# Expert windows of 224 columns, the second product feature-major into sorted on-chip columns, and gates applied before the experts

### Which function is being tuned?

```python
# 1: attention; B,H,S,D = 2,8,768,64
for t in range(S):
    state = gamma * state + einsum('bhd,bhe->bhde', k[:, :, t], v[:, :, t])
    y[:, :, t] = scale * einsum('bhd,bhde->bhe', q[:, :, t], state)
# 2: experts; 1536 tokens of 512 features, E=8, F=1024, capacity = 384
expert_idx = argmax(x @ w_gate); gate_w = softmax(x @ w_gate)[expert_idx]
# tokens beyond an expert's capacity are dropped and give zeros
h = maximum(disp @ w1, 0); y = h @ w2        # per expert
out[i] = gate_w[i] * y[expert_idx[i], pos[i]]
# 3: dense; w_in 512x2048, w_out 2048x512
h = x @ w_in
g = (a0 + a1*h + a2*h**2 + a3*h**3) / (1 + |b0|*|h| + |b1|*h**2 + 1e-6)
return g @ w_out
```

### What was edited?

Each expert takes 224 slots (128 and 96) in place of 256. The second product of an expert is made feature-major by `two`, of 448 and 224 columns, and a copy on ScalarE and a sum on VectorE put it into `xs`, an on-chip array of features by tokens, at a column read from a table (the tokens sorted by expert; a window may run past its expert's tokens, and the next expert's window then overwrites these columns). Stage three reads blocks of 512 columns of `xs` directly; the second HBM buffer, its gathers, the scaling and the turns of stage three are gone. The gates are computed tile by tile in stage one and multiply the rows there. All output rows, also the last block's, are scattered by an indirect DMA. The raw weight buffers, and with them the moments at which `w_out` is loaded and split, are laid out anew: one quarter of `w_out` is split before stage three and three in its first block (before: three and one). Where an expert holds more than 224 tokens, the whole of stage two is done again in 16 windows.

```diff
-    NMAIN = 2
-    NSPILL = ST - NMAIN
+    ROWS = (P, 3 * P // 4)
+    NMAIN = len(ROWS)
+    W = sum(ROWS)
...
+            e.wait_ge(s_gt, 2 * t + 2)
+            gate = gate_all[:, t:t + 1]
-            e.activation(xt[t % 2][:, :], rows_bank(t)[:, :], ACT.Copy).then_inc(s_x, 1)
+            e.activation(xt[t % 2][:, :], rows_bank(t)[:, :], ACT.Copy, scale=gate).then_inc(s_x, 1)
...
+        def act_gate(t):
+            e.wait_ge(s_pick, 3 * t + 1)
+            e.activation(ex[:, :], lg_all[:, t, :], ACT.Exp, scale=-1.0, bias=mx_all[:, t:t + 1]).then_inc(s_ex, 1)
+        def dve_gate(t):
+            e.wait_ge(s_ex, t + 1)
+            e.tensor_reduce(gsum_all[:, t:t + 1], ex[:, :], AX.X, ALU.add).then_inc(s_gs, 1)
+            e.tensor_scalar(gsum_all[:, t:t + 1], gsum_all[:, t:t + 1], 1e-9, None, ALU.add).then_inc(s_gt, 1)
+            e.reciprocal(gate_all[:, t:t + 1], gsum_all[:, t:t + 1]).then_inc(s_gt, 1)
...
-        def pe_down(r, i, par, between=lambda: None):
+        def pe_down(r, i, par, more, between=lambda: None):
-            for s in range(r.nt):
-                wait(e, r.ys, (i * 2 + (par - 1)) * r.nt + (s + 1))
+            wait(e, r.ys, (i * 2 + (par - 1)) * KD + 2)
+            for m in range(KD):
+                if m == 2:
+                    if more:
+                        e.wait_ge(r.xL, (i * 2 + (par + 2)) * NMAIN)
                 for kf in range(KF):
-                    if s == 0 and kf % 2 == 0:
+                    if m == 0 and kf % 2 == 0:
                         e.wait_ge(r.hL, lows(i, par, kf // 2))
-                    last = three(bank[YB + s][:, :], hH[:, kf, toks], hL[:, kf, toks], T1[:, 0, cols], T1[:, 1, cols],
-                                 kf == 0, kf == KF - 1)
+                    last = two(down_pair[m // 2][:, m % 2, :], T1[:, 0, cols], T1[:, 1, cols], hHL[:, :, kf, :],
+                               kf == 0, kf == KF - 1)
...
-        def act_y(r, i, par, s):
-            e.activation(ysb[:, s, :], bank[YB + s][:, :], ACT.Copy).then_inc(r.ys, 1)
-            e.dma_start(dst, ysb[:, s, :].rearrange("p (o n) -> p o n", o=1)).then_inc(r.yst, 16)
+        def act_yt(r, i, par, m, n):
+            e.activation(yt[b][:, lo:lo + n, :], down_pair[b][:, lo:lo + n, W:2 * W], ACT.Copy).then_inc(r.yl, n)
+        def dve_y(r, i, par, m, n, start):
+            e.tensor_tensor(xs[:, m:m + n, bass.ds(start, W)], down_pair[b][:, lo:lo + n, 0:W], yt[b][:, lo:lo + n, :],
+                            ALU.add).then_inc(r.ys, n)
+        def dve_start(r, i, par):
+            return e.value_load(window[0:1, bass.ds(x, 1), w], min_val=0, max_val=NTOK)
...
-            with e.If(n > NMAIN * P):
+            with e.If(n > W):
...
-        OREADY = 3
+        OREADY = 1
...
-        def pe_x2_ready(r):
-        def pool_gather(bk, s):
-        def act_gx(bk, s):
-        def pe_x2(bk, s):
+        def act_x2H_ready(r, kk):
+            e.wait_ge(main.ys, KD * (E - 1) + kk + 1)
+            e.activation(x2H[0][:, kk, :], xs[:, kk, block_cols(0)], ACT.Copy).then_inc(r.x2H, 1)
+        def dve_x2L_ready(r, kk):
+            e.tensor_tensor(xsL[:, kk, block_cols(0)], xs[:, kk, block_cols(0)], x2H[0][:, kk, :].bitcast(F32),
+                            ALU.subtract).then_inc(r.x2L, 1)
...
-            sp_o(NB - 1)
+            for s in range(TB):
+                pool_o(NB - 1, s)
```

More of the change, by code:

```diff
@@ L102, in build_program @@
         row_no = sb(ctx, "row_no", [P, NT])
+        less = sb(ctx, "less", [P, E, E])
+        starts, ends, steps = (sb(ctx, n, [P, ST]) for n in ("starts", "ends", "steps"))
         crowd = sb(ctx, "crowd", [P, 1], I32)
@@ L115, in build_program @@
         T1 = sb(ctx, "T1", [P, 2, KF * DM], F32R)
[L116 to L124, removed]
+        loads = ExitStack()
+        raws = [sb(loads, f"raw{i}", [P, 2, KD * FE]) for i in range(2)]
+        loads.close()
+        outer = ExitStack()
+        w_out_raw = sb(outer, "w_out_raw", [P, FT * DM])
+        outer.close()
+        woL = sb(ctx, "woL", [P, FT * DM], F32R)
+        woH = sb(ctx, "woH", [P, FT * DM], F32R)
+        late_rows = ExitStack()
+        xt = [sb(late_rows, f"xt{i}", [P, DM]) for i in range(2)]
+        fit = [sb(late_rows, f"fit{i}", [P, W], F32R) for i in range(LAST)]
+        mine = [sb(late_rows, f"mine{i}", [P, 1]) for i in range(LAST)]
+        slot_no = sb(late_rows, "slot_no", [P, W])
+        xtH = [sb(late_rows, f"xtH{i}", [P, DM], F32R) for i in range(LAST)]
+        xtL = [sb(late_rows, f"xtL{i}", [P, DM], F32R) for i in range(LAST)]
+        late_rows.close()
+        sums = ExitStack()
+        xs = sb(sums, "xs", [P, KD, COLS])
+        sums.close()
+        xsL = sb(ctx, "xsL", [P, KD, COLS], F32R)
         early = ExitStack()
-        raw1 = sb(early, "raw1", [P, 2, KD * FE])
         att = ExitStack()
@@ L162, in build_program @@
-        hL = sb(early, "hL", [P, KF, NMAIN * P], F32R)
-        ysb = sb(early, "ysb", [P, NMAIN, DM])
+        xHL = sb(early, "xHL", [P, 2, KD, W], F32R)
+        xH, xL = xHL[:, 0, :, :], xHL[:, 1, :, :]
+        hs = [sb(early, f"hs{i}", [P, 2, W]) for i in range(2)]
+        yt = [sb(early, f"yt{i}", [P, 2, W]) for i in range(2)]
+        hHL = sb(early, "hHL", [P, 2, KF, W], F32R)
+        hH, hL = hHL[:, 0, :, :], hHL[:, 1, :, :]
+        spare = ExitStack()
+        w_in_raw = sb(spare, "w_in_raw", [P, KD * FE])
@@ new lines, in build_program @@
+        spare.close()
+        xd = sb(early, "xd", [P, NMAIN, DM])
+        state = [sb(early, f"state{i}", [P, HP, D]) for i in range(2)]
+        wg = sb(early, "wg", [P, KD, QG])
+        lgT = sb(early, "lgT", [P, P])
+        lg_all = sb(early, "lg_all", [P, NT, E])
+        ex = sb(early, "ex", [P, E])
+        hot_all = sb(early, "hot_all", [P, NT, E], BF16)
+        hot_by = sb(early, "hot_by", [P, NT, E])
+        pairs = sb(early, "pairs", [P, E, E])
+        tok = [sb(early, f"tok{i}", [P, E, ST], F16) for i in range(2)]
@@ L182, in build_program @@
         up_pair = [up_low, up_high]
-        bank = [up_low[:, 0, :], up_low[:, 1, :]] + middle + [yrows[:, 0, :], yrows[:, 1, :], up_high[:, 0, :], up_high[:, 1, :]]
+        down_pair = [middle, yrows]
+        bank = [pair[:, b, :] for pair in (up_low, middle, yrows, up_high) for b in range(2)]
         def cc(name):
@@ L219, in dve_const @@
             e.memset(cum[:, :], 0.0).then_inc(s_zm, 1)
+            a = 0
+            for c in range(ST):
+                n = min(ROWS[c % NMAIN], capacity - a)
+                for table, number in ((starts, a), (ends, a + n), (steps, n)):
+                    e.memset(table[:, c:c + 1], float(number)).then_inc(s_zm, 1)
+                a += n
+        TABLES_ZM = 3 + 3 * ST
         def dve_early_tables(e):
@@ L418, in pe_x_stored @@
             for kk in parts:
-                for s in range(NMAIN):
-                    last = e.matmul(x_bank(kk)[:, s * P:(s + 1) * P], xd[:, s, kk * P:(kk + 1) * P], ident,
+                for s, n in enumerate(ROWS):
+                    a = s * P
+                    last = e.matmul(x_bank(kk)[:, a:a + n], xd[0:n, s, kk * P:(kk + 1) * P], ident[0:n, 0:n],
                                     is_transpose=True, start=False, stop=False, skip_group_check=True)
@@ new lines, in dve_windows, with before_sum @@
+        def dve_windows():
+            e = nc.vector
+            def before_sum(out_, numbers, n):
+                e.wait_ge(s_win, n)
+                e.tensor_tensor(pairs[:, :, :], less[:, :, :], numbers[:, None, :].to_broadcast([P, E, E]),
+                                ALU.mult).then_inc(s_win, 1)
+                e.wait_ge(s_win, n + 1)
+                e.tensor_reduce(out_[:, :], pairs[:, :, :], AX.X, ALU.add).then_inc(s_win, 1)
+            e.wait_ge(s_flag, 2)
+            e.tensor_scalar(kept[:, :], count[:, :], float(capacity), None, ALU.min).then_inc(s_win, 1)
+            before_sum(offset, kept, 1)
+            e.wait_ge(s_win, 3)
+            e.tensor_copy(window[:, :, 0], offset[:, :]).then_inc(s_win, 1)
+            e.tensor_scalar(window[:, :, 1], offset[:, :], float(W), float(NTOK), ALU.add, ALU.min).then_inc(s_win, 1)
+            e.tensor_reduce(total[:, :], kept[:, :], AX.X, ALU.add).then_inc(s_win, 1)
+            e.tensor_tensor(count[:, :], count[:, :], kept[:, :], ALU.subtract).then_inc(s_win, 1)
+            before_sum(dropped, count, 7)
+            e.wait_ge(s_win, 9)
+            e.tensor_scalar(dropped[:, :], dropped[:, :], total[:, :], -float(capacity), ALU.add, ALU.add).then_inc(s_win, 1)
+            e.wait_ge(s_win, 10)
+            e.tensor_tensor(dropped[:, :], dropped[:, :], offset[:, :], ALU.subtract).then_inc(s_win, 1)
@@ L892, in pool_x_gather @@
             e = nc.gpsimd
-            wait(e, r.xt, x * r.nt)
-            for s in range(r.nt):
-                c = x * ST + r.first + s
-                e.indirect_dma_start(xd[:, s, :], None, xbuf[:, :],
```

(116 more changed lines are left out.)

704 lines of the change are left out of this document (293 added, 411 removed).

### What does the profiler show before the change?

How to read it: one execution, slowest core, us unless ns; L and a number is a source line. 1 busy time by engine, 2 the same in 40 slices (tenths; PEclk the granted TensorE clock), 3 DMA queues, 4 the chain that set the end, 5 groups by cost and what they waited for, 6 DMA issues and landing times.

```text
span 531.0 us, 8747 instructions
## 1 busy us (share of the span) xinstructions
PE 524.4 (99%) x3204; PEld 438.2 (83%) x3204; DVE 423.2 (80%) x757; ACT 329.2 (62%) x508; POOL 80.5 (15%) x97
## 2 busy tenths in 40 slices
PE   8999999999999999999999999999999999999997
PEld 6888888888888888888788888888888888888885
DVE  3578788685675958568989999988888888787886
ACT  3456548465575746558769877657566666656552
POOL 3535352440100101003010000004000000200000
PEclk9999999999999999999999999999999999999999
DMA  9979979959959366803150010003000000100002
GB/s 223 270 210 265 289 225 403 367 196 382 365 206 352 139 263 215 339 21 100 43 198 1 1 41 0 1 1 120 0 21 20 1 0 1 80 0 1 0 1 80
DMA packets 65055, 72.26 MB, mean 136 GB/s; under 512 B 41202, under 2 KB 41714, under 8 KB 65012
## 3 DMA queue, kind: packets, MB, share of 16 engines
q1 hardware_dynamic: 58596, 57.96, 33.1%
q0 software_dynamic: 3136, 9.46, 5.2%
q10 hardware_dynamic: 3280, 4.28, 2.2%
HBM read 59.09 MB, written 12.60 MB: 135 GB/s over the span
## 4 chain that ended last, share of the span: by engine, by line
PE 97%; DMA 1%; SPq 1%; DVE 0%; issue 0%; POOL 0%; ACT 0%
PE up_low L960 8%; PE up_low L962 8%; PE up_low L961 8%; PE bank L961 6%; PE bank L960 6%; PE bank L962 6%; PE up_high L966 6%; PE up_low L966 5%; PE yrows L960 4%; PE up_high L962 4%; PE yrows L962 4%; PE yrows L961 4%; PE up_high L960 4%; PE up_high L961 4%; PE up_high L967 3%; PE up_low L967 3%
## 5 line engine op out<-in xcount | busy, mean ns | idle before, releaser
L887 DVE TENSOR_TENSOR T<-raw,T 128x1024 fp32r<-128x1024 f32 x60 | 71.5, 1220 | 33.8 <-ACT T L881 33.8
L881 ACT ACTIVATE T<-raw 128x1024 fp32r<-128x1024 f32 x60 | 60.5, 1070 | 32.1 <-PE bank L962 31.6
L960 PE MATMUL up_low<-x2H,T 128*128 128x512 f32 x176 | 69.4, 394 | 0.0
L961 PE MATMUL up_low<-x2L,T 128*128 128x512 f32 x176 | 68.6, 390 | 0.0
L962 PE MATMUL up_low<-x2H,T 128*128 128x512 f32 x176 | 68.6, 390 | 0.0
L1540 ACT ACTIVATE sq<-up_low 128x512 f32<-128x512 f32 x44 | 26.2, 595 | 64.9 <-PE up_low L962 64.6
L1561 DVE SCALAR_TENSOR_TENSOR wa<-sq,coef,wa 128x512 f32<-128x512 f32 x48 | 35.9, 748 | 28.9 <-ACT wa L1542 28.9
L960 PE MATMUL bank<-T,hL 128*128 128x512 f32 x128 | 50.6, 395 | 0.0
L962 PE MATMUL bank<-T,hH 128*128 128x512 f32 x128 | 49.9, 390 | 0.0
L961 PE MATMUL bank<-T,hH 128*128 128x512 f32 x128 | 49.9, 390 | 0.0
L1554 ACT ACTIVATE rc<-wa,cst 128x512 f32<-128x512 f32 x48 | 34.8, 725 | 20.6 <-DVE wa L1561 18.9
(11 more groups left out here) (211 smaller groups left out, 1230.6 us busy)
## 6 DMA issues: line engine op xcount, KB each, us to landing
raw<-in_moe_w_dram SPq DMA_DIRECT2D x14, 2048.0 KB, 11.0
raw<-in_moe_w_dram SPq DMA_DIRECT2D x8, 512.0 KB, 5.2
w_out_raw<-in_moe_w_out_dram SPq DMA_DIRECT2D x4, 1024.0 KB, 16.5
ybuf<-ysb ACTq DMA_DIRECT2D x15, 256.0 KB, 5.8
qin<-in_q_dram SPq DMA_DIRECT2D x12, 256.0 KB, 4.5
kin<-in_k_dram SPq DMA_DIRECT2D x12, 256.0 KB, 4.7
vin<-in_v_dram SPq DMA_DIRECT2D x12, 256.0 KB, 4.5
xbuf<-xt SPq DMA_DIRECT2D x12, 256.0 KB, 3.8
```

What stands on the lines that cost most here:

```text
L881: e.activation(W[w][:, 0, cols], raws[par][:, w, cols], ACT.Copy).then_inc(r.wH[w], 1)
L887: e.tensor_tensor(W[w][:, 1, cols], raws[par][:, w, cols], W[w][:, 0, cols].bitcast(F32), ALU.subtract).then_inc(r.wL[w], 1)
L960: nc.tensor.matmul(out_, aL, bH, start=start, stop=False)
L961: nc.tensor.matmul(out_, aH, bL, start=False, stop=False)
```

### How long did it take before?

| what | value |
|---|---|
| median of three executions | 532.66 us |
| span of the profiled execution | 531.0 us |
| granted TensorE clock | 1.000 |
| PE, matmuls | 524.4 us busy (99%) |
| PEld, weight loads | 438.2 us busy (83%) |
| DVE (VectorE) | 423.2 us busy (80%) |
| ACT (ScalarE) | 329.2 us busy (62%) |
| PE's share of the chain that ended last | 97% |

### What did the forecast say?

TensorE was taken to bound the kernel nearly everywhere, without a gap in the experts. Gains of 15 (experts) and 6 (turns) less 7 of costs gave 14 us: 518.5 us predicted, 8 times in 10 between 509 and 531.

### What happened to the run time?

New time over old: 1.0075, so slower.

The changed kernel takes 536.59 us (median; 536.08 to 538.02) against 532.86 us (532.56 to 533.44) before on the same chip: a ratio of 1.0075, interval [1.006, 1.009]. It is slower, by 0.75%. The profiled execution took 538.02 us with a span of 536.2 us; before, the span was 531.0 us.

A forecast was written before the change was run, and what follows sets the result against it.

The forecast's parts named there:

- Experts, 20 us by columns: In the experts: both products at 21,504 columns take about 9.9 us each, an expert 20.6 instead of 23.06; eight save 20 us.
- Waits for low parts, 0.6 us per expert: In the experts: the second product wants the last low part earlier; an estimated 0.6 us lost per expert leaves 15 us.
- Turns of stage three, 6 us: Stage three loses its turns: 2.3 us before it and eight groups of 0.44 us inside, together 6 us gained.
- Against this stand estimates: Costs set against the gains, at the last tile, the first block and in smaller work: 7 us in all.
- the last tile's gate: End of stage one: several small operations, about 0.16 us or more each with waits, before the first expert's rows; costs 2 us.
- the first block's wait: Start of stage three: the first block now waits for the last expert's sums and splits; costs 3 us.
- ordering the tokens: Sorting tokens by expert; one of three items put together at 2 us of cost.
- later splits of `w_out`: Splitting `w_out` later than before; one of three items put together at 2 us of cost.
- scattering the last rows: Scattering the last output rows at the kernel's end; one of three items put together at 2 us of cost.
- The way to a slower time: In the experts: VectorE's longer queue delays each expert's low parts 2.5 us more than allowed, costing 20 us; kernel 538 us.
- over 224 tokens: In the experts: one holding more than 224 tokens would cost far more; held unlikely, no size given.

### Why was the prediction wrong?

The prediction was 518.5 us, 14 us faster; the kernel became 3.7 us slower. **The main cause: the experts gained most of what was put (12.4 of 15 us) and the turns of stage three 5.8, but the work that the change put at the edges of the stages gave back 23.4 us of the profiled span, where the prediction allowed 7.** Edits of the changed kernel show some 19 us of that in their traces: the gates in stage one cost 6.8, the first block of the last stage 8.2 (3.3 behind the load of late `w_in`, 4.9 for six low parts of `w_out` on VectorE, two of which stood there before), and the scattered tail 4.1. With the rows not multiplied by the gate, the load delayed and the last rows stored plainly, the kernel took 525.94 us instead of 536.59; without the gate's operations as well, 523.56; with those kept, but the late low parts of `w_out` left out instead, 522.16. If the last two savings add up, which wasn't run, they give 525.94 - 2.4 - 3.8 = 519.8 us, an estimate (518.4 by the ratios to the kernel before on each chip). That is near the 518.5 of the prediction, but it is a kernel without the gates, without some low parts and without the scatter of the last rows; what it says is that the loss lies in these places.

Step by step:

- **Experts, 20 us by columns: right in mechanism.** An expert of 32 + 32 pairs of 448 and 224 columns was put at 20.6 us and took 21.10, against 23.06. The pair came every 0.317 us instead of 0.309 at an equal rate per column. (Both products were put at 9.9 us; by its own rate, 10.97 us for 24,576 columns, the second comes to 9.6, a slip of 0.3 us per expert.)
- **Waits for low parts, 0.6 us per expert: the sum fits by luck, the reason doesn't.** The last low part ended 2.6 us after the first product, and TensorE waited for one only in the last expert, 0.56 us. The rate per column made up that difference instead. Over all eight experts 12.4 us were gained (11.8 in six of them, 1.4 in the last after 2.3 us of turns are taken off, less 0.8 in the first, which waits 1.46 us for its gathered rows) where 15 were put.
- **Turns of stage three, 6 us: right.** Eight times 0.44 and 2.3 us of turns no longer stand in TensorE's timeline.
- **"Against this stand estimates", 7 us (the last tile's gate 2, the first block's wait 3, and 2 for ordering the tokens, later splits of `w_out` and scattering the last rows): this is the step that failed.** It named the right places and sized them at a third of what they cost.
  - *The gate of the last tile, 2 us.* It was costed as a few small operations. The gates cost 6.8 us: 3.8 when the rows wait for the gate, since a low part and the gather of the rows hang on it (TensorE stood for 2.22 us, for the last tile but one and not the last, and in the next 5 us its granted clock was 0.50), and 3.1 by the gate's own operations, which go from ScalarE to VectorE in every tile. Where ScalarE stood 2.11 us for weights by DMA, VectorE stood 1.69 us at a sum of 0.16 us, and the next tile's value came 1.9 us late. The Trainium skill, "TensorE: Matmul & The Clock Gate", section "What's actually happening", says that the clock has two states, 1.2 and 2.4 GHz, and follows how busy the array has been of late; the trace agrees, with 224-column matmuls 0.21 us apart at 80.4 us and 0.11 us apart at 76.3 us.
  - *The first block's wait, 3 us, and later splits of `w_out`, a part of 2 us.* The wait that was named, for the last expert's sums and splits, took 1.1 us of TensorE's time (0.51 and 0.59). The load of late `w_in`, issued as the stage starts, kept ScalarE from its first operation (5.29 us without a visible releaser; 2.17 us, all for TensorE, once the load was delayed), and stage three took 3.3 us less with the load delayed. The low parts of `w_out`, six pieces of 1.22 us where two stood before, were counted as if VectorE had room. In the first block it had none: it was full there before the change too, but with six pieces of that size in the block in all, where ten stand now. It was busy for all of 300 to 320 us, its step with a piece took 5.59 us against TensorE's 5.45, and without the six pieces the stage took 4.9 us less.
  - *Scattering the last rows, a part of 2 us.* Four issues 1.28 us apart, three of them after the last matmul's end; with plain stores into a scratch buffer in their place the kernel took 532.51 us, 4.1 less. What the ordering of the tokens cost was not measured.
- **The way to a slower time** was VectorE delaying each expert's low parts, 538 us. The time came out near that by luck, by another way: nothing of the kind shows in the experts. VectorE set the pace in the first block of stage three. No expert went over 224 tokens in a way that the timeline shows: all six periods between turns are 21.1 us.

What stays open: 1.1 to 1.4 us at the very start, where the first tile's value product begins at 12.46 to 12.81 us in all changed versions and at 11.41 before (VectorE's first operation behind the load of the constants starts at 5.75 us, against 4.98), and about 1.6 us in later tiles, where even without gates two steps took 6.42 and 6.30 us (GpSimd waited up to 3.74 us for an input's load there, 1.50 before). Neither was tried. That the late load holds ScalarE up by its instructions, which come by DMA too, fits but is not shown: a 16 KB packet of the profile's instruction queues took 2.2 us beside the load (0.96 with the load delayed), and the next ones began only between 263.25 and 264.0 us, shortly before ScalarE started at 265.56; for which engine they were is not recorded.

### What carries over to other kernels?

When the busiest engine gets less to do, cost what the change puts at the ends of stages as chains, not as sums of short operations: who waits for the operation, what stands behind it on an in-order engine, and what then cannot start. Before work is moved into a stage, compare the second-busiest engine's time per step with the first's in that stage; VectorE at 5.59 us against 5.45 had no room, though it was busy only 81% of the span. A short stop can also cost more than itself: behind the 2.22 us for one tile's gate TensorE ran at the lower clock for the next 5 us. And edits that each take off one such wait should also be run together: here their savings added up.

### What was not expected of the hardware?

- ScalarE stood 5.29 us with nothing to wait for that the profile shows at the start of stage three; with a 2 MB load delayed, that stop was gone and it waited 2.17 us for TensorE alone. Two other versions with the load left early show the stop too (4.87 and 4.72 us), four others with the load delayed do not (2.07 to 2.10 us, for TensorE).
- Moving low parts of 128x1024 to GpSimd slowed VectorE. A piece took 2.82 to 4.01 us there (1.22 on VectorE), and this operation of VectorE beside it took 2.88 us instead of 0.75 (VectorE's timeline of the kernel with the pieces on GpSimd):

```profile
272.75 2.88 DVE L1554 SCALAR_TENSOR_TENSOR wa<-sq,coef,wa 128x512 f32<-128x512 f32 x1
```

  The Trainium skill, "SBUF — State Buffer", section "SBUF: two separate sides", says that a VectorE operation with two SBUF inputs and a GpSimd operation that reads SBUF contend for a shared pair of ports, which whoever starts first holds for its whole instruction while the other stands. The trace agrees: GpSimd was busy with two pieces from 269.37 to 275.07, and the VectorE operation, begun at 272.75, ended only at 275.63, 0.56 us behind the second piece.
- Indirect stores of 128 rows are issued 1.28 us apart, so four of them at the end of the kernel made its tail 7.3 us against 3.2 for plain stores.
